# Leaky ReLU kept in PSUM, key scaling in thirds, first-tile tables in PSUM, one more pick level on ScalarE

## The edit

- `relu_pos` in SBUF goes. The positive part is written over `hid` in PSUM, VectorE adds the scaled negative part there, and `g_hi` and `g_lo` are made from it. `g_hi` and `g_lo` of a step are made in that step and not in the next one. TensorE takes a `hid` bank again only when `g_lo` of the step two before is made.
- The six key scalings of half a chunk, which stood in one piece, are put in two pieces of three at other steps.
- In the first tile VectorE reads its two decay tables from copies in PSUM banks (`acc[0]`, `acc[2]`), which ScalarE writes at the start; the transposed table moves to `acc[1]`.
- In the first tile level 4 is copied by ScalarE (4 more blocks a unit, 7 in all) and no longer picked by VectorE.

```diff
+        rev_table = acc[0][:, 0:PAIRS * HALF].rearrange("p (a t) -> p a t", a=PAIRS)
+        fwd_table = acc[2][:, 0:PAIRS * HALF].rearrange("p (a t) -> p a t", a=PAIRS)
...
-        high_blocks = [(l, b) for l in reversed(range(LOW, LEVELS)) for b in range(CHUNK >> (l + 1))]
+        def low_levels(rep):
+            return LOW - 1 if rep == 0 else LOW
+        def high_blocks(rep):
+            return [(l, b) for l in reversed(range(low_levels(rep), LEVELS)) for b in range(CHUNK >> (l + 1))]
...
+            table = fwd_table if early else power
+            return engine.tensor_tensor(dst, src, spread(table[rows, pairs, 0:m], 2, CHUNK // (2 * m)), ALU.mult)
...
+                table = rev_table if early else power_rev[:, :, CHUNK - HALF:CHUNK]
+                return nc.vector.tensor_tensor(dst, src, spread(table[0:ROWS, pairs, HALF - m:HALF], 2,
                                                                 CHUNK // (2 * m)), ALU.mult)
...
-                for l in range(1, LOW):
+                for l in range(1, low_levels(rep)):
...
-            def lo_part(s, slot, buf):
+            def lo_part(s, j):
                 dve.wait_ge(ghi_done, s + 1)
-                nc.vector.tensor_tensor(g_lo[:, slot], relu_pos[:, buf], g_hi[:, slot].bitcast(F32),
+                nc.vector.tensor_tensor(g_lo[:, j % RING], hid[j % 2][:, 0:TILE], g_hi[:, j % RING].bitcast(F32),
                                         ALU.subtract).then_inc(glo_done, 1)
...
                 nc.vector.scalar_tensor_tensor(
-                    relu_pos[:, j % 2], relu_neg[:, j % 2], neg_slope[:, j:j + 1], relu_pos[:, j % 2],
+                    hid[j % 2][:, 0:TILE], relu_neg[:, j % 2], neg_slope[:, j:j + 1], hid[j % 2][:, 0:TILE],
                     ALU.mult, ALU.add).then_inc(g_done, 1)
...
+                    activate(s, j)
                     if ends_chunk:
+                        add_diagonal(c, (odd + cc) % 2, tok)
                     if end is not None:
                         x_lo_part(CHUNKS_PER_TILE * t + end, odd, end, tok)
+                    if unit:
                         banks = level_banks(rep, p)
+                        advance_state(...)
+                        pick_scores(p % 2, banks, rep)
+                    lo_part(s, j)
+                    if unit and p == 2:
+                        sum_diagonal(c, (odd + cc) % 2)
+                    if rep == 1 and j == 0:
+                        keys_of(0, 1, range(1, LEVELS))
+                    following = cc + 1 < CHUNKS_PER_TILE or more
+                    if unit and p == 1 and following:
+                        keys_of(cc + 1, 0, range(1, 4))
+                    if unit and p == 3 and following:
+                        keys_of(cc + 1, 0, range(4, LEVELS))
+                    if ends_chunk and following:
+                        keys_of(cc + 1, 1, range(1, 4))
+                    if rep < TILES and p == 0 and cc > 0 and (cc < CHUNKS_PER_TILE or more):
+                        keys_of(cc, 1, range(4, LEVELS))
...
+            act.wait_ge(s_table, 3 * (LEVELS - 1))
+            nc.scalar.activation(rev_table[:], power_rev[:, :, CHUNK - HALF:CHUNK], ACT.Copy).then_inc(tables_in, 1)
+            nc.scalar.activation(fwd_table[:], power[:, :, 0:HALF], ACT.Copy).then_inc(tables_in, 1)
...
-                        act.wait_ge(glo_done, s - 1)
-                    nc.scalar.activation(relu_pos[:, j % 2], hid[j % 2][:, 0:TILE], ACT.Relu)
-                    nc.scalar.activation(relu_neg[:, j % 2], hid[j % 2][:, 0:TILE], ACT.Relu, scale=-1.0
-                                         ).then_inc(relu_done, 1)
+                        act.wait_ge(g_done, s - 1)
+                    nc.scalar.activation(relu_neg[:, j % 2], hid[j % 2][:, 0:TILE], ACT.Relu, scale=-1.0)
+                    nc.scalar.activation(hid[j % 2][:, 0:TILE], hid[j % 2][:, 0:TILE], ACT.Relu).then_inc(relu_done, 1)
...
-                    if rep > 1 or j >= 1:
-                        act.wait_ge(g_done, s)
-                        hi_part(s - 1, (j - 1) % RING, relu_pos[:, (j - 1) % 2])
                     u = unit_at(j)
                     if rep < TILES and u:
                         copy_high(PAIRS * (CHUNKS_PER_TILE * t + u[0]) + u[1], u[1], u[1] % 2, rep)
+                    hi_part(s, j)
...
                     if rep > 1 or j >= 2:
-                        pe.wait_ge(relu_done, s - 1)
+                        pe.wait_ge(glo_done, s - 1)
```

More of the change, by code:

```diff
@@ L95, in build @@
         g_lo = sb("g_lo", [P, RING, TILE], F32R)
-        relu_pos = sb("relu_pos", [P, 2, TILE])
         relu_neg = sb("relu_neg", [P, 2, TILE])
@@ L154, in build @@
         s_ptr = sem("s_ptr")
+        tables_in = sem("tables_in")
         s_ptok = sem("s_ptok")
@@ L224, in build, with picked_through @@
         last_slots = {5: 2 * STEPS - 3, 8: 2 * STEPS - 2, 11: 2 * STEPS - 1}
-        high_blocks = [(l, b) for l in reversed(range(LOW, LEVELS)) for b in range(CHUNK >> (l + 1))]
+        def low_levels(rep):
+            return LOW - 1 if rep == 0 else LOW
+        def high_blocks(rep):
+            return [(l, b) for l in reversed(range(low_levels(rep), LEVELS)) for b in range(CHUNK >> (l + 1))]
+        def picked_through(w, rep):
+            first = CHUNKS_PER_TILE * PAIRS
+            if rep == 0:
+                return len(high_blocks(0)) * (w + 1)
+            return len(high_blocks(1)) * (w + 1) + first * (len(high_blocks(0)) - len(high_blocks(1)))
         def token_bank(rep, cc):
@@ L240, in chunk_end_before, with scale_queries, scale_query_level @@
             return cc - 1 if p == 0 and cc > 0 else None
-        def scale_queries(engine, par, x, q):
+        def scale_queries(engine, par, x, q, early=False):
             for l in range(1, LEVELS):
-                last = scale_query_level(engine, par, x, q, l)
+                last = scale_query_level(engine, par, x, q, l, early)
             return last
-        def scale_query_level(engine, par, x, q, l):
+        def scale_query_level(engine, par, x, q, l, early):
             pairs = slice(2 * x, 2 * x + 2)
@@ L255, in scale_query_level @@
                 "p a (i m) -> p a i m", m=m)
-            return engine.tensor_tensor(dst, src, spread(power[rows, pairs, 0:m], 2, CHUNK // (2 * m)), ALU.mult)
+            table = fwd_table if early else power
+            return engine.tensor_tensor(dst, src, spread(table[rows, pairs, 0:m], 2, CHUNK // (2 * m)), ALU.mult)
         @block.sync
@@ L476, in power_by_token, with scale_keys, scale_key_level @@
                 dve.wait_ge(s_ptr, 1)
-                nc.vector.tensor_copy(power_tok[:], acc[0][:].rearrange(
+                nc.vector.tensor_copy(power_tok[:], acc[1][:].rearrange(
                     "p (a h d) -> p a h d", a=PAIRS, h=2)[:, :, :, 0:D]).then_inc(s_ptok, 1)
-            def scale_keys(c, par, x):
+            def scale_keys(c, par, x, early=False):
                 reached(dve, score_done, 4 * c + 2 * x - 2)
                 for l in range(1, LEVELS):
-                    last = scale_key_level(par, x, l)
+                    last = scale_key_level(par, x, l, early)
                 last.then_inc(key_done, 1)
-            def scale_key_level(par, x, l):
+            def scale_key_level(par, x, l, early):
                 pairs = slice(2 * x, 2 * x + 2)
@@ L491, in scale_key_level, with advance_state @@
                 dst = keys[0:ROWS, x, l - 1].rearrange("p (a i b m) -> p a i b m", a=2, b=2, m=m)[:, :, :, 0]
-                return nc.vector.tensor_tensor(dst, src, spread(power_rev[0:ROWS, pairs, CHUNK - m:CHUNK], 2,
+                table = rev_table if early else power_rev[:, :, CHUNK - HALF:CHUNK]
+                return nc.vector.tensor_tensor(dst, src, spread(table[0:ROWS, pairs, HALF - m:HALF], 2,
                                                                 CHUNK // (2 * m)), ALU.mult)
-            def advance_state(c, cpar, p, batch_ends, bank):
+            def advance_state(c, cpar, p, batch_ends, bank, rep):
                 w = PAIRS * c + p
                 dve.wait_ge(score_done, w + 1)
-                dve.wait_ge(high_picked, len(high_blocks) * (w + 1))
+                dve.wait_ge(high_picked, picked_through(w, rep))
                 reached(dve, state_done, w - PAIRS + 1)
@@ L512, in advance_state, with pick_scores @@
                 last.then_inc(state_done, 1)
-            def pick_scores(par, banks, between=None):
+            def pick_scores(par, banks, rep, between=None):
                 dve.sem_clear(pick_done)
-                for l in range(1, LOW):
+                for l in range(1, low_levels(rep)):
                     m = 1 << l
@@ L526, in pick_scores @@
                     nc.vector.copy_predicated(dst, pick, src).then_inc(
-                        pick_done if l < LOW - 1 else mask_done, 1)
+                        pick_done if l < low_levels(rep) - 1 else mask_done, 1)
                     if between:
@@ L573, in level @@
                     def level(l):
```

(84 more changed lines are left out.)

## What the kernel has to compute

```python
for t in range(S):                                   # per batch and head
    cur = np.einsum('bhd,bhe->bhde', u[None] * kt, vt)
    y[:, :, t] = np.einsum('bhd,bhde->bhe', rt, state + cur)
    state = w[None, :, :, None] * state + np.einsum('bhd,bhe->bhde', kt, vt)
...
h = x @ w_in;  g = np.maximum(h, 0.0) + alpha * np.minimum(h, 0.0);  x = g @ w_out
...
h = x @ w_in;  g = h * np.tanh(np.log1p(np.exp(h)));                 out = g @ w_out
```

## The kernel as it stood

| stretch (us) | length | PE | DVE | ACT | POOL | what runs |
|---|---|---|---|---|---|---|
| 0 to 100 | 100 | 58.9 | 90.3 | 22.2 | 64.4 | first tile, then the start of joint work (about 85) |
| 100 to 190 | 90 | 83.8 | 82.1 | 39.4 | 71.1 | joint work, weights being split |
| 190 to 640 | 450 | 432.6 | 355.5 | 164.9 | 334.2 | joint work |
| 640 to 1117 | 477 | 470.6 | 340.5 | 375.0 | 26.9 | second MoE |

### One profiled run, no edit

One profiled execution on the slowest core, in us unless ns is written; L12 is line 12 of the kernel. 1 busy time (PEld: TensorE's weight loads), 2 busy tenths in 40 slices (PEclk: granted clock), 3 DMA queues, 4 the chain that ended last, 5 costly groups with the idle time before them and its releaser, 6 DMA issues.

```text
span 1116.8 us, 20161 instructions
## 1 busy us (share of the span) xinstructions
PE 1045.9 (94%) x6540; PEld 1031.9 (92%) x6540; DVE 868.4 (78%) x2010; ACT 601.5 (54%) x1427; POOL 496.6 (44%) x752
## 2 busy tenths in 40 slices
PE   3659999999999999999999999999999999999998
PEld 3658889999898999999999999999999999999998
DVE  9998998877777777778877744587777777777776
ACT  2114444334333334334333346788888888888886
POOL 6568877777775777777777606200000000000000
PEclk8868999999999999999999999999999999999999
DMA  3241341112221222112112123210000001000000
GB/s 106 67 125 56 115 121 50 51 58 67 65 75 46 64 71 68 54 50 72 50 50 72 37 71 118 87 58 22 22 23 21 29 13 42 21 0 21 1 22 22
DMA packets 22001, 61.03 MB, mean 55 GB/s; under 512 B 3104, under 2 KB 9376, under 8 KB 21920
## 3 DMA queue, kind: packets, MB, share of 16 engines
q1 hardware_dynamic: 19616, 50.55, 14.9%
q10 hardware_dynamic: 2304, 9.44, 2.1%
HBM read 50.54 MB, written 9.44 MB: 54 GB/s over the span
## 4 chain that ended last, share of the span: by engine, by line
PE 78%; DVE 12%; issue 4%; ACT 3%; DMA 1%; DVEq 0%; ACTq 0%
PE acc L989 31%; PE hid L973 23%; PE lev_b L1018 5%; PE lev_a L1018 5%; DVE scratch L492 4%; PE lev_b L973 4%; PE lev_a L973 4%; PE tok L1040 3%; DVE scores L526 2%; PE lev_b L1012 2%; DVE g_lo L626 1%; DVE scratch L256 1%; PE tok L1035 1%; ACT relu_neg L856 1%; DVE state L509 1%
## 5 line engine op out<-in xcount | busy, mean ns | idle before, releaser
L256 POOL TENSOR_TENSOR scratch<-rk_rows,power 48x128 f32<-48x128 f32 x528 | 265.5, 535 | 77.0 <-PE lev_a L1018 71.0
L989 PE MATMUL acc<-g_hi,w_hi 128*128 128x384 f32 x768 | 268.8, 350 | 1.6 <-ACT result L810 1.6
L989 PE MATMUL acc<-g_hi,w_lo 128*128 128x384 f32 x768 | 258.4, 336 | 0.0
L855 ACT ACTIVATE relu_pos<-hid 128x384 f32<-128x384 f32 x128 | 62.8, 490 | 307.4 <-PE hid L973 294.1
L973 PE MATMUL hid<-x_hi,w_hi 128*128 128x384 f32 x576 | 194.4, 337 | 2.2 <-issue 1.6
L973 PE MATMUL hid<-x_hi,w_lo 128*128 128x384 f32 x576 | 193.8, 336 | 0.0
L644 DVE SCALAR_TENSOR_TENSOR relu_pos<-relu_neg,neg_slope,relu_pos 128x384 f32<-128x384 f32 x128 | 94.2, 736 | 108.9 <-ACT relu_neg L856 104.9
L989 PE MATMUL acc<-g_lo,w_hi 128*128 128x384 f32 x768 | 175.1, 335 | 0.4 <-DVE g_lo L626 0.3
L989 PEld LDWEIGHTS acc<-g_hi,w_hi 128*128 128x128 f32 x768 | 144.9, 189 | 3.8 <-ACT result L810 1.9
L989 PEld LDWEIGHTS acc<-g_hi,w_lo 128*128 128x128 f32 x768 | 144.9, 189 | 0.0
L989 PEld LDWEIGHTS acc<-g_lo,w_hi 128*128 128x128 f32 x768 | 137.2, 188 | 1.3 <-DVE g_lo L626 0.6
(11 more groups left out here) (107 smaller groups left out, 1972.9 us busy)
## 6 DMA issues: line engine op xcount, KB each, us to landing
rkv_tok<-rkv SPq DMA_DIRECT2D x24, 576.0 KB, 4.9
w_raw<-weights SPq DMA_DIRECT2D x32, 384.0 KB, 3.0
rk_rows<-rk_t SPq DMA_DIRECT2D x48, 192.0 KB, 3.3
prev<-rkv SPq DMA_DIRECT2D x48, 192.0 KB, 4.6
x_dram<-result ACTq DMA_DIRECT2D x8, 576.0 KB, 3.0
rkv_tok<-x_dram SPq DMA_DIRECT2D x8, 576.0 KB, 3.8
out<-result ACTq DMA_DIRECT2D x8, 576.0 KB, 2.8
bonus_tok<-bonus SPq DMA_DIRECT2D x1, 192.0 KB, 6.3
```

The costliest lines, as they stand in the source:

```text
L256: return engine.tensor_tensor(dst, src, spread(power[rows, pairs, 0:m], 2, CHUNK // (2 * m)), ALU.mult)
L855: nc.scalar.activation(relu_pos[:, j % 2], hid[j % 2][:, 0:TILE], ACT.Relu)
L989: last = nc.tensor.matmul(acc[d][:, 0:TILE], w[:, j, cols], g[:, j % RING], start=j == 0 and g is g_hi and w is w_hi, stop=j == STEPS - 1 ...
```

## Expected

VectorE was taken to bound the first 85 us and TensorE the joint stage; first tile 11, key scalings 13 and leaky ReLU 1 sum to 25 us, from 1118.3 to 1093 us, range 1081 to 1106.

## Timing with the edit

New time over old: 0.9654, so faster.

The kernel after takes 1079.55 us (median of 4 runs, 1078.66 to 1079.98) against 1118.15 us (4 runs) for the kernel before. The ratio is 0.9654, with a 95% interval of 0.9637 to 0.9671, so it is 38.6 us faster. The profiled execution has a span of 1077.6 us, against 1116.8 us.

A forecast was written before the change was run, and what follows sets the result against it.

The forecast's parts named there:

- the second MoE: The stage after the joint stage: claimed not to change.
- decay tables in PSUM: First tile, VectorE: 42 key scalings save about 7.5 us; 48 query scalings, if falling to some 400 ns, about 4 us.
- leaky ReLU in PSUM: VectorE's two passes (717 and 807 ns) go toward 550, 0.4 us a step, bounding only around 85 to 190 us; 1 us.
- key scalings in thirds: Joint stage: scalings put a step or more ahead should be ready; 13 of 16.5 us of TensorE's waits counted.
- level 4 on ScalarE: First tile: moving the level-4 pick to ScalarE takes twelve passes of 0.35 us off VectorE, 4 us.
- The reading of TensorE's waits: Joint stage: TensorE's largest idle time is a chunk's first score waiting for key scalings, 11.0 and 5.5 us.
- strongest way to be slower: Up-projections wait for g_lo, behind picks and hi_part; 0.3 us in each of 112 steps costs 34 us, ending at 1127 us.

## Afterwards

### Why the prediction was wrong

The kernel went from 1118.15 to 1079.55 us, 38.6 us faster, where 25 us (1093 us, range 1081 to 1106) were forecast. The direction was right and the sum too small.

The main cause of the outcome is that VectorE was late everywhere before the second MoE and that three parts of the change each relieve it. More than half of what they bring one by one (15.1 and 8.8 us, below) comes from passes that no longer read two SBUF operands and so no longer wait for GpSimd: with one operand in PSUM a key or query scaling took 290 ns where it had taken 582 and 482 ns, and one that fell beside four GpSimd instructions in a row had lasted 5.15 us. Put alone into the kernel before, decay tables in PSUM brought 15.1 us (1102.63 us), leaky ReLU in PSUM with both parts of g in one step 17.1 us (1100.58 us), key scalings in thirds 10.5 us (1107.14 us), and level 4 on ScalarE nothing that can be measured (1117.0 us). They add up to 43 us with level 4 left out, and the whole brought 38.6, because two of them shorten the same waits: alone the thirds took 15.3 us and leaky ReLU 11.8 us off the joint stage (first MoE with attention beside it), together they took 21.3 us.

- **The step that failed: leaky ReLU in PSUM was counted as 1 us,** "0.4 us a step off an engine that bounds only around 85 to 190 us". Alone it brought 17.1 us. Three things are missing from that 1 us. First, the stretch in which VectorE was said to bound was given almost nothing. From the first up-projection to the first copy of results VectorE was busy 92.5 of 101.4 us and made 17 g_lo passes, so 0.4 us a step is already 7 us there (an estimate). The two passes took 849 and 846 ns in that stretch and fell to 615 and 551 ns with this part alone, and moving only the values into PSUM brought the first copy of results 5.2 us sooner. Second, that an engine busy for 75% of the joint stage is off its path was a wrong inference: the same move shortened that stage by 4.1 us. TensorE's waits there for key scalings, which the prediction gave to the place of the scalings alone, fell from 14.4 to 6.2 us with the scalings still in one piece.
- **Third, the order of that part was not priced at all.** With the new order and the values kept in SBUF the kernel took 1109.38 us, 7.6 us faster, nearly all of it in the joint stage, and the waits for key scalings fell from 14.4 to 8.9 us; moving only the values into PSUM brought the other 8.8 us. What in the order helps was not taken apart. From the code, g_lo now stands behind the picks and behind the scalings at a chunk's end, and no longer ahead of them; that this is the cause is argued, not shown.
- **Key scalings in thirds were counted as 13 of 16.5 us.** Alone they took every such wait from the joint stage and shortened it by 15.3 us, and lengthened the stretch ahead of it by 2.5 us. With the rest of the change in place they were worth 5.9 us (7.0 us against the kernel before measured beside it): the kernel after with the scalings whole took 1085.4 us.
- **The reading of TensorE's waits was a little too small.** The prediction took the idle time to be gained from the 16.5 us in which matmuls waited for key scalings. The joint stage gave 21.3 us, while all waits of matmuls in it came to some 18 us. 4.8 us more lay in matmul rows counted as busy; weight loads, 507.7 us in both kernels, show the whole.
- **Decay tables in PSUM were counted as 11.5 us on VectorE, with scalings falling to about 400 ns.** They fell to 290 ns, so 42 key and 48 query scalings gave about 21 us by these means. The 400 ns was itself a mean that held waits for GpSimd: the same key scaling with GpSimd idle beside it took 0.28 us. About 5 us of it was lost again: additions of two SBUF operands took 8.5 us and not 3.2. The first up-projection came 12.6 us earlier with this part alone and 14.1 us with all, where 11 us were forecast for all.
- **Moving the level-4 picks to ScalarE was counted with 4 us** of VectorE time. VectorE was busy 3.6 us less, but nothing of it could be measured in the kernel's time.
- **Nothing was said of the second MoE but that it doesn't change.** It became 2.8 us longer, with three waits for the copies that free the accumulators instead of one. It became longer only in kernels in which ScalarE copies level 4 in the first tile: also with the scalings whole (401.45 us) and with level 4 alone (400.47 us, before 398.85), and in none of the four other changed kernels (398.86 to 398.92 us). In those three ScalarE pauses twice in that stage with no releaser in the profile (1.03 us each in the kernel after), and the late copies follow. So this loss goes with the level-4 part; what the pauses are, no run shows.
- **The prediction's strongest way to be slower didn't come about.** It held that up-projections would wait for g_lo, 0.3 us in each of 112 steps. In the joint stage TensorE waited for it once, for 1.3 us.

### What to carry to other kernels

Before an engine is called off the path because it is idle a quarter of the time, look at the waits that end by it: here less work ahead of the late piece shortened them, with the piece left whole. And where an engine is said to bound a stretch, multiply what is saved in a step by the steps of that stretch before writing down a small number. Where VectorE works beside GpSimd, give its two-operand passes one operand in PSUM, and price them by a row taken while GpSimd is idle, not by the mean. A piece that is put earlier to serve one wait delays what stands behind it, so see first whether the engine has room in that stretch; here the same edit gained 15 us in one stage and lost 2.5 us in another.

### What the hardware showed that was not expected

- A VectorE pass with two SBUF operands, which takes 0.28 us with GpSimd idle, took 5.15 us while GpSimd ran four instructions back to back, and ended 0.15 us after the last of them. It did not finish between any two of them.
- The relief goes both ways. With the values of VectorE's two passes moved to PSUM and nothing else changed, GpSimd's query scalings went from 540 to 468 ns.
- VectorE passes with an operand in PSUM cost about as much as those in SBUF that meet no GpSimd work. The addition of the negative part, which also writes to PSUM, took 0.60 to 0.62 us in each of 128 steps; with the values in SBUF, in the kernel before, it took 0.60 us at the least and 1.57 us at the most. g_lo took 552 ns out of PSUM in the joint stage, and the same form with both operands in SBUF 550 ns in the second MoE, where GpSimd is idle.
